# Second feed-forward stage: the up-projection by seven block products of sums, with the experts run over two token pairs and then over the third

**Profiler page.** One profiled execution on the slowest core, in us unless ns is written; L12 is line 12 of the kernel. 1 busy time (PEld: TensorE's weight loads), 2 busy tenths in 40 slices (PEclk: granted clock), 3 DMA queues, 4 the chain that ended last, 5 costly groups with the idle time before them and its releaser, 6 DMA issues.

```text
span 2207.8 us, 36874 instructions
## 1 busy us (share of the span) xinstructions
PE 2189.3 (99%) x12658; PEld 2030.7 (92%) x12658; DVE 1103.5 (50%) x1985; ACT 466.6 (21%) x1106; POOL 122.5 (6%) x119
## 2 busy tenths in 40 slices
PE   8999999999999999999999999999999999999999
PEld 7889999999999999999999999999999999999998
DVE  6997554555435654444444444444444444444444
ACT  6763222122212111111111111111111111111111
POOL 5642000000200000000000000000000000000000
PEclk9999999999999999999999999999999999999999
DMA  6410100000000010000000000000000100000002
GB/s 172 126 47 1 57 29 0 28 19 19 0 20 20 21 37 19 19 19 19 19 19 19 27 30 19 19 19 19 19 19 19 35 22 19 19 19 19 19 0 85
DMA packets 44260, 63.93 MB, mean 29 GB/s; under 512 B 3520, under 2 KB 26048, under 8 KB 44224
## 3 DMA queue, kind: packets, MB, share of 16 engines
q1 hardware_dynamic: 44224, 63.47, 8.8%
HBM read 58.74 MB, written 4.72 MB: 29 GB/s over the span
## 4 chain that ended last, share of the span: by engine, by line
PE 95%; DVE 3%; issue 1%; ACT 0%; POOL 0%; DVEq 0%; ACTq 0%; POOLq 0%
PE ps L470 31%; PE ps L471 31%; PE ps L472 31%; PE ps L393 1%; PE ps L427 1%; DVE row_max L817 1%; DVE denom L830 1%; PE ps L389 0%; PE ps L548 0%; DVE w_hi L918 0%; PE ps L408 0%; ACT expo L611 0%; DVE sumsq L891 0%; DVE acc L896 0%; DVE w_lo L935 0%
## 5 line engine op out<-in xcount | busy, mean ns | idle before, releaser
L470 PE MATMUL ps<-x_hi,w_hi 128*128 (+2 forms) x2304 | 743.7, 323 | 1.2 <-DVE hidden L946 0.7
L472 PE MATMUL ps<-x_hi,w_lo 128*128 (+2 forms) x2304 | 743.1, 323 | 0.0
L471 PE MATMUL ps<-x_lo,w_hi 128*128 (+2 forms) x2304 | 743.0, 322 | 0.0
L1042 DVE SCALAR_TENSOR_TENSOR acc<-ps,prob,acc 128x512 f32 (+1 forms) x522 | 391.6, 751 | 311.2 <-PE ps L472 310.9
L1027 DVE SCALAR_TENSOR_TENSOR act_lo<-ps,act_hi 128x384 fp32r<-128x384 f32 x384 | 212.7, 557 | 491.4 <-ACT act_hi L752 491.4
L472 PE MATMUL ps<-w_hi,act_lo 128*128 128x512 f32 x1152 | 450.1, 391 | 0.0
L471 PE MATMUL ps<-w_lo,act_hi 128*128 128x512 f32 x1152 | 449.9, 391 | 0.0
L470 PE MATMUL ps<-w_hi,act_hi 128*128 128x512 f32 x1152 | 448.6, 389 | 0.0
L470 PEld LDWEIGHTS ps<-x_hi,w_hi 128*128 128x128 f32 x2304 | 432.9, 188 | 5.7 <-ACT sumsq L651 1.0
L471 PEld LDWEIGHTS ps<-x_lo,w_hi 128*128 128x128 f32 x2304 | 432.9, 188 | 3.7
L472 PEld LDWEIGHTS ps<-x_hi,w_lo 128*128 128x128 f32 x2304 | 432.9, 188 | 0.0
(11 more groups left out here) (96 smaller groups left out, 1267.5 us busy)
## 6 DMA issues: line engine op xcount, KB each, us to landing
w_raw<-w SPq DMA_DIRECT2D x64, 512.0 KB, 4.0
v_t<-v_win SPq DMA_DIRECT2D x16, 384.0 KB, 4.5
k_t<-kT SPq DMA_DIRECT2D x16, 288.0 KB, 3.1
q_pad<-qT SPq DMA_DIRECT2D x32, 144.0 KB, 3.9
result<-acc SPq DMA_DIRECT2D x5, 768.0 KB, 3.6
w_raw<-w_gate SPq DMA_DIRECT2D x6, 512.0 KB, 3.6
w_raw<-w_val SPq DMA_DIRECT2D x6, 512.0 KB, 4.6
w_raw<-w_out SPq DMA_DIRECT2D x6, 512.0 KB, 5.7
```

The source lines that it names most:

```text
L470: nc.tensor.matmul(dst, wh, xh, start=(m == 0), stop=False)
L471: nc.tensor.matmul(dst, wh, xl, start=False, stop=False)
L472: last = nc.tensor.matmul(dst, wl, xh, start=False, stop=(m == n - 1))
L1042: nc.vector.scalar_tensor_tensor(out=o, in0=ps[:, 4 + t, :], scalar=weight, in1=o, op0=ALU.mult, op1=ALU.add).then_inc(o_free, 1)
```

**Starting point.**

| | before |
|---|---|
| time, median of 3 runs | 2210.33 us (2209.63 to 2210.83) |
| span of the profiled execution | 2207.8 us |
| PE busy | 2189.3 us, 99% |
| PE weight load busy | 2030.7 us, 92% |
| VectorE busy | 1103.5 us, 50% |
| ScalarE busy | 466.6 us, 21% |
| GpSimd busy | 122.5 us, 6% |
| granted TensorE clock | 0.9 or more of full speed in every slice |
| from 1200 to 1600 us: PE, VectorE, ScalarE busy | 400.00, 179.98, 63.52 us |

**Task.**

```python
def _moe2_ref(x, w_gate, w1, w2):
    N, D = x.shape                      # 2304, 512
    E = w_gate.shape[1]                 # 8
    logits = x @ w_gate
    logits = logits - logits.max()
    P = np.exp(logits)
    for _ in range(8):
        P /= P.sum(1, keepdims=True) + 1e-09
        P /= P.sum(0, keepdims=True) + 1e-09
        P *= N / E
    out = np.zeros((N, D), dtype=np.float32)
    for e in range(E):
        h = np.maximum(x @ w1[e], 0.0)  # w1[e] is 512 x 1024
        ye = h @ w2[e]                  # w2[e] is 1024 x 512
        out += P[:, e:e + 1] * ye
    return out.astype(np.float32)
```

**Patch.** The tokens of the second stage are taken in three pairs of 384-token tiles. For one unit, the 512 x 256 block of w1 is cut in 2 x 2 blocks of 256 x 128 and the pair of tiles in 2 x 2 blocks of 256 features x 384 tokens. The four blocks of hidden values, which took eight block products, are now made of seven products of blocks and of sums of blocks (Winograd's form of Strassen's scheme). Each product is 6 matmuls of 384 columns (two chunks of 128 features, three matmuls each), so a pair and unit has 42 where it had 48. GpSimd makes the four sums of weights for each unit and the four sums of inputs for each pair; ScalarE and VectorE split seven blocks of weights (1792 columns in place of 1024), VectorE does five additions of 384 columns on the products of each pair and unit, and GpSimd makes the lower part of w2. Three PSUM banks hold the products, and four banks, in turn, hold the six output tiles of a pair (before, four banks held the hidden values and three the output tiles of one tile of tokens). PE alternates `up2` of step k+1 with `down2` of step k, a step being one pair in one unit: 96 steps. Since the inputs of only two pairs fit in SBUF, all 32 units run over two pairs first and then all 32 again over the third, so that w1 and w2 are loaded and split twice; the inputs of the third pair are made between the two, and the output of the first two is stored there. The logits are now plain fp32 products, in a stretch of their own behind the first `up2`, with the four chunks of features in four column groups. All buffers are placed by hand in one arena, and the accumulator is laid out by chunk of features and not by tile.

```diff
+OPS = 7
+A11, A12, A22, S1, S2, S3, S4 = range(OPS)
+B11, B21, B22, T4, T1_, T2_, T3 = range(OPS)
+X_ORDER = (T1_, T2_, B21, B22, T3, T4, B11)
+PRODUCTS = ((A11, B11, 0, True), (S2, T2_, 1, True), (S1, T1_, 2, True), (A12, B21, 0, False),
+            (S3, T3, 1, False), (S4, B22, 2, False), (A22, T4, 1, False))
+P1, P6, P5, C11, U3, C12, C21 = range(1, OPS + 1)
+OUT_BANK, ROUTE_BANK = 3, 7
+FPE = F2 // FU
+FPS = E * FPE
...
+            def sum_w1(m):
+                pool.wait_ge(w1_loaded, 16 * m + 16)
+                pool.wait_ge(w1_ready, m)
+                lower, upper = w1_raw[:, 0:HALF_D, :], w1_raw[:, HALF_D:DC, :]
+                nc.gpsimd.tensor_tensor(w1_sum[:, 0, :, :], lower[:, :, P:FU], upper[:, :, P:FU], ALU.add
+                                        ).then_inc(w1_step, 1)
+                nc.gpsimd.tensor_tensor(w1_sum[:, 2, :, :], lower[:, :, 0:P], lower[:, :, P:FU], ALU.subtract
+                                        ).then_inc(w1_step, 1)
+                pool.wait_ge(w1_step, 3 * m + 1)
+                nc.gpsimd.tensor_tensor(w1_sum[:, 1, :, :], w1_sum[:, 0, :, :], lower[:, :, 0:P], ALU.subtract
+                                        ).then_inc(w1_step, 1)
+                pool.wait_ge(w1_step, 3 * m + 3)
+                nc.gpsimd.tensor_tensor(w1_sum[:, 3, :, :], upper[:, :, 0:P], w1_sum[:, 1, :, :], ALU.subtract
+                                        ).then_inc(w1_sum_ready, 1)
+            def leave_w2(m, slot):
+                pool.wait_ge(w2_hi_ready, m + 1)
+                nc.gpsimd.tensor_tensor(w2_lo[slot][:], w2_raw[:], w2_hi[slot][:].bitcast(F32), ALU.subtract
+                                        ).then_inc(w2_ready, 1)
...
-            def up2(s, tile, slot, par):
...
-            def down2(s, par, slot):
...
+            def up2(k, m, pair_slot, slot):
+                pe.wait_ge(w1_ready, m + 1)
+                for a, b, bank, opens in PRODUCTS:
+                    dst = ps[:, bank, 0:TS]
+                    if not (isinstance(k, int) and k == 0):
+                        if (a, b) == (A11, B11):
+                            pe.wait_ge(h_ready, 4 * k - 3)
+                        elif (a, b) == (S2, T2_):
+                            pe.wait_ge(sum_ready, 5 * k)
+                    if (a, b) == (A12, B21):
+                        pe.wait_ge(p1_copied, k + 1)
+                    elif (a, b) == (S3, T3):
+                        pe.wait_ge(sum_ready, 5 * k + 1)
+                    elif (a, b) == (S4, B22):
+                        pe.wait_ge(sum_ready, 5 * k + 2)
+                    elif (a, b) == (A22, T4):
+                        pe.wait_ge(sum_ready, 5 * k + 3)
+                    for c in range(HALF_D):
+                        hi, lo = w1_hi[slot][:, a, c, :], w1_lo[slot][:, a, c, :]
+                        x_hi, x_lo = x2[:, pair_slot, b, 0, c, :], x2[:, pair_slot, b, 1, c, :]
+                        nc.tensor.matmul(dst, hi, x_hi, start=(opens and c == 0), stop=False, skip_group_check=True)
+                        nc.tensor.matmul(dst, hi, x_lo, start=False, stop=False, skip_group_check=True)
+                        last = nc.tensor.matmul(dst, lo, x_hi, start=False, stop=(c == HALF_D - 1),
+                                                skip_group_check=True)
+                    last.then_inc(prod_ready, 1)
+            def down2(k, m, par, slot):
+                pe.wait_ge(h_ready, 4 * k + 4)
+                pe.wait_ge(w2_ready, m + 1)
+                for i in range(OUTS):
+                    if not (isinstance(k, int) and k == 0 and i < 4):
+                        pe.wait_ge(o_free, OUTS * k + i - 3)
+                    side, cols = i // 3, slice(i % 3 * P, (i % 3 + 1) * P)
+                    split_products(ps[:, OUT_BANK + (2 * par + i) % 4, :],
+                                   [((h_hi[:, par, side, f, cols], h_lo[:, par, side, f, cols]),
+                                     (w2_hi[slot][:, f, :], w2_lo[slot][:, f, :])) for f in range(FC)]
+                                   ).then_inc(o_ready, 1)
             def logits(tile):
-                if tile:
-                    pe.wait_ge(logit_copied, tile)
+                if tile >= 4:
+                    pe.wait_ge(logit_copied, tile - 3)
                 for c in range(DC):
-                    for m, x in enumerate(x_cols(c, tile * T2, T2)):
-                        last = nc.tensor.matmul(ps[:, 7, 0:T2], route_w[:, c, :], x,
-                                                start=(c == 0 and m == 0), stop=(c == DC - 1 and m == 1))
+                    last = nc.tensor.matmul(ps[32 * c:32 * (c + 1), OUT_BANK + tile % 4, 0:TS], route_w[:, c, :],
+                                            acc1[:, c, tile * TS:(tile + 1) * TS], start=True, stop=True)
...
+            pe.wait_ge(gv_free, GV_FREE0 + 2 * NT1 * U1)
+            pe.wait_ge(x2_ready, OPS)
+            up2(0, 0, 0, 0)
+            pe.wait_ge(route_w_ready, 4)
+            pe.wait_ge(y_free, Y_FREE0 + DC * NT1 * U1)
+            for tile in range(NTS):
+                logits(tile)
+            turn_logits()
+            pe.wait_ge(x2_ready, 2 * OPS)
...
+            def both_pairs(m, slot):
+                up2(2 * m + 1, m, 1, slot)
+                down2(2 * m, m, 0, slot)
+                up2(2 * m + 2, m + 1, 0, 1 - slot)
+                down2(2 * m + 1, m, 1, slot)
+            with pe.Fori(1, E - 1) as e:
+                with pe.Fori(0, FPE // 2) as half:
                     for slot in range(2):
-                        unit = UE * e + 2 * half + slot
-                        with pe.Fori(0, NT2 // 2) as i:
-                            pe.wait_ge(w_ready, unit + (W_READY0 + U1 + 1))
-                            s = NT2 * unit + 2 * i
-                            for a in range(2):
-                                up2(s + a, 2 * i + a, slot, a)
-                            for a in range(2):
-                                down2(s + a, a, slot)
+                        both_pairs(FPE * e + 2 * half + slot, slot)
+            for m in range(FPS - FPE, FPS - 1):
+                both_pairs(m, m % 2)
+            up2(2 * FPS - 1, FPS - 1, 1, 1)
+            down2(2 * FPS - 2, FPS - 1, 0, 1)
+            pe.wait_ge(x2_ready, 3 * OPS)
+            up2(2 * FPS, FPS, 0, 0)
+            down2(2 * FPS - 1, FPS - 1, 1, 1)
+            def last_pair(m, slot):
+                up2(m + (FPS + 1), m + 1, 0, 1 - slot)
+                down2(m + FPS, m, slot, slot)
...
+            def split_w1_unit(m, slot):
+                act.wait_ge(w1_loaded, 16 * m + 16)
+                nc.scalar.activation(w1_hi[slot][:, A11:A12 + 1, :, :].rearrange("p a c n -> p (a c) n"),
+                                     w1_raw[:, :, 0:P], ACT.Copy)
+                nc.scalar.activation(w1_hi[slot][:, A22, :, :], w1_raw[:, HALF_D:DC, P:FU], ACT.Copy)
+                act.wait_ge(w1_sum_ready, m + 1)
+                nc.scalar.activation(w1_hi[slot][:, S1:S4 + 1, :, :].rearrange("p a c n -> p (a c n)"),
+                                     w1_sum[:].rearrange("p a c n -> p (a c n)"), ACT.Copy).then_inc(w1_hi_ready, 1)
...
+            def upper_h(k, par, side, f, src):
+                nc.scalar.activation(h_hi[:, par, side, f, :], src, ACT.Relu).then_inc(h_hi_ready, 1)
+            def work2(k, par):
+                act.wait_ge(prod_ready, OPS * k + P1)
+                if not (isinstance(k, int) and k == 0):
+                    act.wait_ge(h_ready, 4 * k)
+                nc.scalar.activation(p1_c21[:], ps[:, 0, 0:TS], ACT.Copy).then_inc(p1_copied, 1)
+                act.wait_ge(prod_ready, OPS * k + C11)
+                if not (isinstance(k, int) and k < 2):
+                    act.wait_ge(o_ready, OUTS * k - OUTS)
+                upper_h(k, par, 0, 0, ps[:, 0, 0:TS])
+                act.wait_ge(sum_ready, 5 * k + 3)
+                upper_h(k, par, 1, 1, y_c22[:])
+                act.wait_ge(sum_ready, 5 * k + 4)
+                upper_h(k, par, 1, 0, u2_c12[:])
+                act.wait_ge(sum_ready, 5 * k + 5)
+                upper_h(k, par, 0, 1, p1_c21[:])
...
+            def last_pair(m, slot):
+                work2(m + (FPS + 1), 1 - slot)
+                split_w1_unit(m + 2, slot)
+                split_w2_unit(m + 1, 1 - slot, m + FPS)
...
+            def leave_w1(m, slot):
+                dve.wait_ge(w1_hi_ready, m + 1)
+                for dst, raw in (((A11, A12), w1_raw[:, :, 0:P]), ((A22, A22), w1_raw[:, HALF_D:DC, P:FU]),
+                                 ((S1, S4), w1_sum[:].rearrange("p a c n -> p (a c) n"))):
+                    hi, lo = (w[slot][:, dst[0]:dst[1] + 1, :, :].rearrange("p a c n -> p (a c) n") for w in (w1_hi, w1_lo))
+                    last = nc.vector.tensor_tensor(lo, raw, hi.bitcast(F32), ALU.subtract)
+                last.then_inc(w1_ready, 1)
+            def leave_x2(pair, slot, ops):
+                for op in ops:
```

(202 more changed lines are left out.)

457 lines of the change are left out of this document (212 added, 245 removed).

**Effect.** The edit saved 1.0% of the run time.

| | before | after |
|---|---|---|
| time, median | 2210.47 us (2209.63 to 2210.83, 4 runs) | 2188.03 us (2186.16 to 2190.35, 4 runs) |
| ratio after to before | | 0.990, 95% interval 0.9886 to 0.9914 |
| span of the profiled execution | 2207.8 us | 2186.1 us |

What follows compares the result with a forecast made beforehand. The prediction took PE, never idle, to bound the second stage. Its terms were -100 us of matmuls, +50 of waits and +25 of one-off costs, -25 us in sum; it forecast 2182 us, between 2145 and 2216 us.

Steps and rivals of the forecast that it cites:

- 576 up matmuls less, at 0.173 us, are 100 us: Second stage on PE: 576 of 4608 up matmuls go, nothing else moves off PE, 576 x 0.173 = 100 us.
- PE waits about 0.8 us in some 62 steps, 50 us: Steps that split weights: first output tile added at 6.3 us, fifth could start at 5.6; waits 50 us in all.
- VectorE's load of 11.6 us fits in 15.7 us, so that order and not load is the trouble: VectorE in one 15.7 us step: about 9.5 us plus 2.1 us of weight columns fits in sum, not in order.
- One-off costs of 25 us: Plain fp32 logits, third pair's inputs made in front of PE (about 8 us), normalisation on a fuller VectorE: 25 us.
- GpSimd, busy in every step, could stretch the chain to 1.8 us and the time to 2247 us: Split chain: GpSimd or longer semaphore hops raise the wait to 1.8 us a step, about 2247 us; slower, chance 0.10.

**Why the prediction was right, and where its terms were off.**

The prediction said 2182 us, between 2145 and 2216, and faster; measured were 2188.03 us, 0.990 of before. The kernel gained 1.0% although PE runs 4.4% fewer matmuls, and the main cause is this: 576 matmuls less gave PE 97 us, and 74 us of them went again in longer steps of the second stage, where PE waits for VectorE and, behind the longest waits, runs at the lower clock. (A step is one pair of token tiles in one unit; there are 96.) The largest part, 39 us, is an order: in each step in which the next unit's weights are split, VectorE waits for ScalarE's upper parts and writes its lower parts before it makes the addition that frees the first bank of the output ring. With those operations moved behind two output additions and nothing taken away, the kernel took 2153.7 us, 34 us less.

- *576 up matmuls less, at 0.173 us, are 100 us.* Right: one step took 16.52 us before and 15.51 us after where nothing waits, 96 x 1.01 = 97 us. An eighth product put back ahead of the seven in 88 steps cost 95 us (2282.93 us).
- *PE waits about 0.8 us in some 62 steps, 50 us.* The mechanism was right, the size a little high: 0.60 to 0.73 us in 57 regular steps, 39 us, and a few steps of the first expert beside. Part of the excess was in the working: a first addition done at 6.3 us and a fifth tile that could start at 5.6 us leave 0.7 us, not 0.8, and 62 x 0.7 is 43 us. The first output tile was added 5.9 us behind the up-projection and not 6.3, as ScalarE began the weight split after 1.2 us and not 1.4 and needed 1.9 us and not 2.0. With six matmuls more, an eighth product behind the seven of each up-projection, the wait was gone: steps with and without a split took the same 16.6 us, and the kernel 2235.85 us, 25 us more than before.
- *VectorE's load of 11.6 us fits in 15.7 us, so that order and not load is the trouble.* Right: the moved split left every operation in place and brought steps of 16.2 us down to 15.5.
- *One-off costs of 25 us.* This term was too small, and its parts were not those named. In the steps of the first expert and of the passage to the third pair it was 35 us. The passage was put at 8 us and took 17 us: 12.0 us of wait, 2.4 us of half clock behind it, and about 2 us in the next step, where w2 is split ahead of w1. Without the making of the third pair's inputs the kernel took 2173.4 us, 15 us less. The steps of the first expert gave 18 us; without the normalisation rounds the kernel took 2177.7 us, 10 us less. Another 3 us net lie in the start of the second stage, with its wait of 3.6 us for VectorE. The logits, named first among the costs, were none: 24 fp32 products (48 matmuls in the trace) in four column groups took 4.35 us, and turning them 4.23 us, in place of 48 split ones at 0.17 us, 8.3 us, and 18 small ones that turned them.
- *GpSimd, busy in every step, could stretch the chain to 1.8 us and the time to 2247 us.* It did not: the split took VectorE 2.1 us as estimated. GpSimd does stop VectorE elsewhere, as the last section says.
- *What the prediction did not have.* The attention started 6.5 us earlier (its first matmul at 5.98 and not 12.50 us), and 4.7 us of this were lost again ahead of the second stage, 3.3 of them in waits of PE while VectorE and GpSimd made inputs of the second stage. Why GpSimd, which the attention waits for there, was earlier is not shown.
- *2182 us.* The terms as written, -100 + 50 + 25 = -25 us, give 2185 us; the last 3 us have no source. Measured, the second stage gained 97 - 39 - 18 - 17 - 3 = 20 us, and what stands ahead of it 2 us. That the forecast was this close is in part luck: the high wait term and the low one-off term nearly cancelled, and so did the earlier start of the attention and what was lost again behind it.

**What to carry to other kernels.**

When work is taken off an engine that is never idle, go through one period of the loop by the clock for each bank that it will want, and not by the sum of the helpers' busy time: a helper at 65% made PE wait in two steps of three, because 3.3 us (1.2 us of waiting for another engine and 2.1 us of splitting weights that only the next up-projection reads) stood ahead of the one operation that frees a bank. Put what frees a buffer first and what prepares the next block second; here that was worth more than the whole change. Count what happens once as well: the passage between the two phases that left PE without work for 12 us cost those and 2.4 us at the slower clock behind them. And look at the start of the program as well: here 6.5 us of the difference between the kernels arose before the first matmul of the attention, far from what was changed.

**What the runs showed of the hardware that was not expected.**

- VectorE and GpSimd block each other, by whole instructions. VectorE's lower parts of 128x768, both inputs in SBUF, took 0.91 us each alone (1.82 us for two) and 2.5 us each while GpSimd summed (5.03 us for two). In the kernel with the split moved, a VectorE operation of 256 columns took 1451 ns in the mean, against 419 ns where it did not meet GpSimd's 1024-column subtraction, and GpSimd's subtraction went from 2897 ns down to 2487 ns, since it no longer waited for VectorE. The Trainium skill says so in "SBUF — State Buffer", section "Who interferes with whom": a VectorE instruction with two SBUF inputs contends with a GpSimd instruction that reads SBUF, and whichever starts first keeps the shared port to its end. By that rule, the trace agrees: of two VectorE operations begun at 1808.24 us with the split moved, the second ended at 1811.46 us, 0.3 us behind GpSimd's subtraction (1808.73 to 1811.18 us).
- In a wait of PE of 12 us the granted clock fell: it was 0.57 of full speed in the mean over the last 9 us of the wait (1641 to 1650 us) and 0.51 over the 6 us behind it; the matmuls came back to their usual distance at 1656 us, 6 us after PE had resumed.
- What the clock takes behind the same wait differs between profiles. In one step behind the first expert, VectorE weighs the six finished sums (2.46 us) ahead of its additions, and PE waits 2.9 us in every profile; over the 8 us behind this wait the granted clock was 0.61 in the changed kernel (step of 21.5 us), 0.79 with the split moved (20.3 us) and 1.00 without the normalisation rounds (18.7 us). The stretch behind the logits, from 626 to 640 us, was at 0.91 in the changed kernel and at 0.77 with the split moved, with the same instructions ahead of it; this moved the first two distances by 3 us. So a profile of one execution sizes such a one-off cost only to a few us.
